# Attention in units of three blocks: a unit's logarithms placed two steps earlier, more of them ahead of the step loop, and the carry factors taken on GpSimd and read from PSUM

**Trace summary.** One profiled execution on the slowest core, in us unless ns is written; L12 is line 12 of the kernel. 1 busy time (PEld: TensorE's weight loads), 2 busy tenths in 40 slices (PEclk: granted clock), 3 DMA queues, 4 the chain that ended last, 5 costly groups with the idle time before them and its releaser, 6 DMA issues. The chain is left out here.

```text
span 921.1 us, 15092 instructions
## 1 busy us (share of the span) xinstructions
PE 851.7 (92%) x5783; PEld 791.2 (86%) x5783; DVE 592.8 (64%) x865; ACT 529.1 (57%) x804; POOL 149.0 (16%) x165
## 2 busy tenths in 40 slices
PE   6689899998997759999995999999999999999998
PEld 4478678777786549999995999999999999999998
DVE  5768788888662766877861665555565555555453
ACT  7676787687553304546542656555555555555554
POOL 2343343325130022332321000000000000000000
PEclk9989989989998869999997999999999999999999
DMA  4332433321313225757722120000100000000000
GB/s 158 133 104 70 138 105 104 104 78 30 126 45 130 95 87 197 274 208 265 259 85 85 52 78 26 26 26 1 45 9 26 27 26 26 27 27 1 26 1 26
DMA packets 27239, 77.36 MB, mean 84 GB/s; under 512 B 3625, under 2 KB 16225, under 8 KB 25121
## 3 DMA queue, kind: packets, MB, share of 16 engines
q1 hardware_dynamic: 24864, 69.33, 22.2%
q0 software_dynamic: 2304, 7.08, 2.3%
HBM read 63.71 MB, written 12.59 MB: 83 GB/s over the span
## 5 line engine op out<-in xcount | busy, mean ns | idle before, releaser
L1699 DVE SCALAR_TENSOR_TENSOR tb<-tb,ps_ffn 128x384 f32<-128x384 f32 x128 | 65.2, 551 | 112.0 <-ACT tb L1648 112.0
L1727 PE MATMUL ps_ffn<-x_hi,w_ffn_hi 128*128 128x384 f32 x384 | 131.8, 343 | 4.5 <-DVE tb L1699 3.0
L1727 PE MATMUL ps_ffn<-w_ffn_hi,g_hi 128*128 128x384 f32 x384 | 132.1, 344 | 0.9 <-DVE g_lo L1707 0.9
L1729 PE MATMUL ps_ffn<-x_hi,w_ffn_lo 128*128 128x384 f32 x384 | 130.6, 340 | 0.0
L1728 PE MATMUL ps_ffn<-x_lo,w_ffn_hi 128*128 128x384 f32 x384 | 130.3, 339 | 0.0
L1729 PE MATMUL ps_ffn<-w_ffn_hi,g_lo 128*128 128x384 f32 x384 | 129.8, 338 | 0.0
L1728 PE MATMUL ps_ffn<-w_ffn_lo,g_hi 128*128 128x384 f32 x384 | 129.6, 338 | 0.0
L1644 ACT ACTIVATE tb<-tb 128x768 f32<-128x768 f32 x64 | 54.1, 846 | 90.9 <-DVE tb L1693 90.9
L1707 DVE TENSOR_TENSOR g_lo<-tb,g_hi 128x768 fp32r<-128x768 f32 x64 | 61.4, 959 | 58.4 <-ACT g_hi L1655 58.4
L1655 ACT ACTIVATE g_hi<-tb 128x768 fp32r<-128x768 f32 x64 | 54.2, 847 | 69.4 <-DVE tb L1699 69.4
L1727 PEld LDWEIGHTS ps_ffn<-x_hi,w_ffn_hi 128*128 128x128 f32 x384 | 72.8, 190 | 7.7 <-DVE tb L1699 5.4
(11 more groups left out here) (218 smaller groups left out, 1855.3 us busy)
## 6 DMA issues: line engine op xcount, KB each, us to landing
w_raw<-w_in SPq DMA_DIRECT2D x16, 1536.0 KB, 6.4
qk<-qk_in SPq DMA_DIRECT2D x24, 384.0 KB, 3.3
v<-v_in SPq DMA_DIRECT2D x24, 192.0 KB, 3.4
x_all<-x_sb SPq DMA_DIRECT2D x4, 1152.0 KB, 4.6
xg<-x_all SPq DMA_DIRECT2D x24, 192.0 KB, 3.0
out<-ob SPq DMA_DIRECT2D x24, 192.0 KB, 1.9
re<-a_re_in SPq DMA_DIRECT2D x7, 576.0 KB, 3.9
im<-a_im_in SPq DMA_DIRECT2D x7, 576.0 KB, 4.9
```

The source lines that it names most:

```text
L1699: dve.scalar_tensor_tensor(t[:, f], t[:, f], 1.0, psH[j % 2][:, f], ALU.subtract, ALU.mult)\
L1727: pe.matmul(out_ap, l_hi, r_hi, start=start, stop=False)
L1729: return pe.matmul(out_ap, l_lo, r_hi, start=False, stop=stop)
```

**Starting point.**

| what | value |
|---|---|
| median of 3 runs | 922.66 us (921.8 to 923.03) |
| the profiled execution's own time / its span | 922.86 us / 921.1 us |
| 60 to 100 us: PE, DVE, ACT busy of 40; granted clock | 34.86, 32.66, 31.14; 0.89 |
| 100 to 140 us: the same | 39.13, 32.10, 29.53; 0.89 |
| 180 to 220 us: the same | 39.13, 34.74, 30.41; 0.91 |
| yT written by ScalarE (once a step, 24 in all) | first 45.1 us, last 286.0 us |
| 100 to 220 us, means: log sum matmul (L653, two a block) | 496 ns |
| decay exponentials (L316, L317, one each a block) | 491 and 485 ns |
| log ratio, tangent, maximum, minimum on DVE | 1348, 1348, 1340, 1338 ns |

**Task.**

```python
mag = sqrt(a_re**2 + a_im**2); scale = minimum(mag, 0.999) / (mag + 1e-6)   # a = scale * (a_re + i a_im)
for t in range(768):                                                       # B=4, H=8, D=48
    S = a[:, :, t, :, None] * S + einsum('bhd,bhe->bhde', k[:, :, t], v[:, :, t])
    y[:, :, t] = einsum('bhd,bhde->bhe', q[:, :, t], real(S))
x = y as 3072 rows of 384
x[rows with x @ w_skip > 0] += gate * relu(x @ w1[e]) @ w2[e]      # best of 8 experts
out = (h * tanh(softplus(h))) @ w_out, h = x @ w_in
```

**Modification.** On VectorE, q and k of a block are decayed by one multiplication of 768 columns (before: q there, k on GpSimd). The products that make a unit's carry factors move to GpSimd; their transpose stays in one of two PSUM places beside the state sums and is read there by the advance, without the copy gT. A unit's Ln and Exp (log_re, log_tan, log_norm), its log ratio and its log sums stand one to two steps earlier, and so do its decays. Ahead of the loop now stand the log norm of unit 2, the log sums and decays of blocks 3 to 5, the carry of unit 1 and log_re of unit 3. In a step with k = 2 the sines are ahead of the evacuations, and the rotation of the next block but one is complete on VectorE in that step (before: its decay there, its turning one step later).

```diff
...
     ps = ctx.enter_context(nc.psum_tensor("ps_att", [P, 8, 512], F32))
-    psP, psG = ps[:, 0, 0:DM], ps[:, 0, DM:512]
+    psP = ps[:, 0, 0:DM]
     psT = [ps[:, 1], ps[:, 2], ps[:, 3]]
     psA = [ps[:, 4], ps[:, 5]]
     psY, psKV = ps[:, 6], ps[:, 7]
+    psG = [ps[:, 7, DM + 32 * i:DM + 32 * (i + 1)] for i in range(2)]
...
                 k_c = qk_t[par][:, 1]
-                pool.wait_ge(qk_in[par], 16 * (n // 2 + 1))
-                pool.wait_ge(e_ok, n + 1)
-                pool.tensor_tensor(k_c, k_c, decay[w % 2][:, r, 1], ALU.mult).then_inc(ke_ok, 1)
...
-                pool.wait_ge(ke_ok, n + 1)
+                pool.wait_ge(qke_ok, n + 1)
                 pool.wait_ge(trig_ok, w + 1)
...
                 k, w = phase(n)
-                if n == 1:
-                    square(3)
-                if k == 1 and n and w + 1 < NU:
-                    square(w + 1)
+                if k == 2 and w + 2 < NU:
+                    square(w + 2)
                 if n + 2 < NT:
                     rotate_k(n + 2)
+                if k == 1 and w < NU:
+                    carry(w)
...
                 if w >= 2 and r == 0:
-                    act.wait_ge(qe_ok, START[w - 1])
-                    act.wait_ge(ke_ok, START[w - 1])
+                    act.wait_ge(qke_ok, START[w - 1])
...
             log_norm(1)
-            inverse_of(2)
+            log_re(2)
             decays(1)
             decays(2)
+            log_tan(2)
+            carry_exp(1)
...
+            absolute(0, slice(0, 1))
             rotation(0)
...
-            absolute(1)
+            absolute(1, slice(0, 2))
             rotation(1)
             act.preload_act_table_set(LOG_EXP)
-            log_tan(2)
-            carry_exp(1)
-
...
+            log_norm(2)
+            evacuate(0, 0)
+            evacuate(0, 1)
+            evacuate(0, 2)
+            decays(UC)
+            evacuate(0, 3)
+            decays(UC + 1)
+            decays(UC + 2)
+            log_re(3)
             for n in range(NT):
                 k, w = phase(n)
...
+                more = n + 1 < NT
+                if k == 0:
                     if w < NU:
...
+                        decays(START[w])
+                    if w + 2 < NU:
+                        log_re(w + 2)
+                    if n:
                         result(n - 1)
...
                     if w < NU:
...
+                        decays(START[w] + 1)
                     if w + 1 < NU:
...
+                        log_tan(w + 1)
+                if k == 1:
+                    if n and w + 1 < NU:
+                        log_norm(w + 1)
+                    if n:
+                        result(n - 1)
                     if w < NU:
                         carry_exp(w)
...
+                        absolute(w, slice(0, 2))
+                if k == 2:
                     if w < NU:
...
+                        absolute(w, slice(2, UC))
                         rotation(w)
...
+                    if n:
+                        result(n - 1)
                     if w + 1 < NU:
                         angle(w + 1)
...
                         act.preload_act_table_set(LOG_EXP)
+                if more:
+                    for u in range(3):
+                        evacuate(n + 1, u)
+                if k == 0 and w < NU:
+                    decays(START[w] + 2)
+                if n == 0:
+                    log_re(4)
+                if n == 1:
+                    log_norm(3)
+                if more:
+                    evacuate(n + 1, 3)
+                if n == 0:
+                    log_tan(3)
+                if k == 1 and w < NU:
+                    act.preload_act_table_set(TRIG)
+                columns(n)
             result(NT - 1)
...
                 dve.wait_ge(th_round, n + 1)
                 dve.tensor_tensor(frac[w % 2][:, r], sums_of(n), turns[n % 2][:], ALU.subtract).then_inc(th_frac, 1)
-            def carry(w):
...
-            def carry_turned(w):
-                rows = LEN[w] - no_carry(w)
-                dve.wait_ge(g_tr, w)
-                dve.tensor_copy(gT[w % 2][:, :, 0:rows], psG[0:2 * D, 0:H * rows].rearrange("p (h g) -> p h g", h=H))\
-                   .then_inc(g_ok, 1)
...
+            def rotate_q(n):
                 par, (w, r) = n % 2, place(n)
                 q_c = qk_t[par][:, 0]
                 dve.wait_ge(qk_in[par], 16 * (n // 2 + 1))
                 dve.wait_ge(e_ok, n + 1)
-                dve.tensor_tensor(q_c, q_c, decay[w % 2][:, r, 0], ALU.mult).then_inc(qe_ok, 1)
-
-            def turn_q(n):
-                par, (w, r) = n % 2, place(n)
-                q_c = qk_t[par][:, 0]
+                dve.tensor_tensor(qk_t[par][:], qk_t[par][:], decay[w % 2][:, r], ALU.mult).then_inc(qke_ok, 1)
                 if n >= 2:
...
-                row = r - no_carry(w)
-                g = gT[w % 2][:, :, row:row + 1].broadcast_to([2 * D, H, D])
+                row, rows = r - no_carry(w), LEN[w] - no_carry(w)
+                g = psG[w % 2][0:2 * D, 0:H * rows].rearrange("p (h g) -> p h g", h=H)[:, :, row:row + 1].broadcast_to([2 * D, H, D])
...
-                dve.wait_ge(g_ok, w)
+                dve.wait_ge(g_tr, w)
                 dve.tensor_tensor(new[:], new[:], g, ALU.mult).then_inc(state_ok, 1)
...
+            wrap(0)
+            rotate_q(0)
+            wrap(1)
+            wrap(2)
+            rotate_q(1)
+            log_mag(2)
             lowest(2)
-            wrap(0)
-            turn_q(0)
-            for n in range(1, UC + 1):
-                wrap(n)
+            log_ratio(2)
+            highest(2)
+            tangent(3)
+            wrap(UC)
             for n in range(NT):
                 k, w = phase(n)
...
                 mask(n)
...
+                if k == 0:
                     if w + 1 < NU:
                         lowest(w + 1)
...
+                if k == 1 and w < NU:
+                    wrap(START[w] + 1)
+                if k == 2:
+                    if n == 1:
+                        log_mag(3)
+                    elif w + 1 < NU:
+                        log_ratio(w + 1)
+                    if w + 2 < NU:
+                        tangent(w + 2)
+                if n % NC < CK:
+                    advance(n)
+                if k == 0 and w + 1 < NU:
+                    log_mag(w + 1)
+                if k == 2 and w + 1 < NU:
+                    highest(w + 1)
+                if n + 2 < NT:
+                    rotate_q(n + 2)
+                if n == 0:
+                    lowest(3)
+                if n == 1:
+                    log_ratio(3)
+                if k == 0 and w < NU:
+                    wrap(START[w])
+                if k == 1 and w < NU:
+                    wrap(START[w] + 2)
         @block.tensor
         def _(pe):
             def log_sums(n):
                 w, r = place(n)
                 pe.wait_ge(logr_ok, w + 1)
...
+                if n > UC:
...
             def angle_sums(n):
                 w, r = place(n)
                 pe.wait_ge(theta_ok, w + 1)
-                pe.wait_ge(e_ok, START[w])
+                pe.wait_ge(e_ok, START[w] + LEN[w])
                 pe.wait_ge(th_frac, n)
-                if r == 0 and w > 2:
-                    pe.wait_ge(g_ok, w - 1)
                 first = n % NC == 0
                 if not first:
...
                 pe.wait_ge(g_pre, w)
-                pe.wait_ge(e_ok, START[w] + LEN[w])
-                pe.wait_ge(th_frac, max(2 * UC, START[w] + LEN[w]))
                 for h in range(H):
-                    mm = pe.transpose(psG[0:2 * D, h * rows:(h + 1) * rows],
+                    mm = pe.transpose(psG[w % 2][0:2 * D, h * rows:(h + 1) * rows],
                                       g_both[0:rows, h].rearrange("p r d -> p (r d)"), ident[0:rows, 0:rows])
                 mm.then_inc(g_tr, 1)
...
-                    log_sums(s + 1)
-                elif k == 0 and w - 1 < NU:
-                    carry_turn(w - 1)
-                elif k == 1 and w < NU:
-                    angle_sums(s + 2)
-                elif k == 2 and w < NU:
-                    log_sums(s + 2)
+                if k == 0 and w < NU:
+                    log_sums(START[w] + 1)
+                if k == 1 and w < NU:
+                    angle_sums(START[w] + 1)
+                if k == 2 and w < NU:
+                    pe.wait_ge(state_ok, kv_index(n))
+                    carry_turn(w)
                 pe.wait_ge(v_in[par], 16 * (n // 2 + 1))
                 if n == 0:
                     pe.wait_ge(th_frac, UC)
                 if c < CK:
-                    pe.wait_ge(kv_read, kv_index(n))
+                    pe.wait_ge(state_ok, kv_index(n))
                     for h in range(H):
                         mm = pe.matmul(psKV[0:2 * D, h * D:(h + 1) * D], krot[par][:, h].rearrange("p r d -> p (r d)"),
                                        v_t[par][:, h * D:(h + 1) * D], start=True, stop=True)
```

(121 more changed lines are left out.)

128 lines of the change are left out of this document (4 added, 124 removed).

**Forecast.** TensorE was taken to bound the attention steps that prepare a unit, at a granted clock of 0.89. The sum was 922.7 - 16 (later steps) + 1 (entry) + 3 (late carry products) = 911 us, range 898 to 927 us.

**After the run.** The edit cost 0.8% of the run time.

The changed kernel takes 928.51 us (median of 6 runs, 927.37 to 932.08) where the kernel before takes 922.71 us in the same session (6 runs, 921.8 to 924.61): ratio 1.008, 95% interval 1.006 to 1.010. It is 5.8 us slower. The profiled execution took 927.87 us, with a span of 926.1 us (before 921.1).

A forecast was written before the change was run, and what follows sets the result against it.

The forecast's parts named there:

- 16 us less for later steps: Attention steps: removing TensorE's wait for the turning of q saves 3.2 us in each of about five groups of three steps.
- 1 us more for the entry: Entry and steps 0 to 5: the longer entry is given back by the early steps, all but about 1 us.
- 3 us more for late carry products: GpSimd's carry products may come late for their transpose, up to 0.5 us a unit, 3 us in all.
- six steps at 10.3 us would give back all but about 1 us: Steps 0 to 5: about 13 us a step before; at 10.3 us they return nearly all the longer entry.
- The first scores were put near 46 us: Entry: first scores expected near 46 us, where they started at 31.15 us before the change.
- the parts named: Entry: log norm, log ratio and three turns of sum, two exponentials and hand-over, about 2 us each, ahead of first scores.
- one wait of TensorE, 1.74 us: Once in three steps TensorE stands 1.74 us behind the carry transposes, until VectorE has turned the next block's q.
- 1.5 us of slow matmuls: Behind that wait the clock has fallen and the next groups are slow: some 1.5 us per three steps.
- VectorE gains little: In three steps the joint decay adds about 1.2 us to VectorE, against 1.7 us of carry products and copy leaving.
- The strongest way to the other side: VectorE and ScalarE cannot keep shorter steps, clock stays low, 15 us of entry return only 10: 928 us; slower 0.23.

**Why the prediction was wrong.**

The forecast was 911 us, which is 16 us less for later steps, 1 us more for the entry and 3 us more for late carry products. The kernel took 928.51 us, against 922.71 us before.

**The main cause is the entry, which the new schedule makes longer and which isn't paid back.** The step that failed was "six steps at 10.3 us would give back all but about 1 us". The end of step 5 came 13.35 us late (120.10 against 106.75 us), not 1 us, and the steps behind it won back only 8.9 us. Two sizes in it were off.

The first size is the start of the loop. The first scores were put near 46 us and came at 54.90 us. The log sums cost 2.7 us each, against about 2 us; the parts named, at about 2 us each, make 10 us of the 15 us forecast, and nothing in the forecast stood for the other 5 us. Not named were these: the first turning starts 4.6 us later behind ScalarE's logarithms; the first evacuation follows it after 9.98 us instead of 0.65 us, because the log norm and a wait of ScalarE for VectorE's sum of the logarithms (2.73 us) now stand ahead of it, which leaves TensorE idle for 8.66 us; and the granted clock is 0.64 from 25 to 50 us, where it was 0.94. The second size is the pace: steps 0 to 5 took 65 us from the first scores on, 10.9 us a step where I had put 10.3 us.

Three runs bear on the entry as the cause. With the new schedule and none of the relief of VectorE (q and k decayed apart, carry products on VectorE) the end of step 5 was 15.6 us late, and the kernel took 926.14 us. With the relief and neither the new schedule nor its entry it was 1.0 us late, and the kernel took 916.39 us. With two cuts in the entry's chain alone (the sum of the logarithms in VectorE's idle time, log sums in three PSUM banks) step 0 ended 6.67 us sooner and the attention 3.78 us; the median, 925.66 us, is lower too, though within the spread of the runs. No run has the new schedule in the loop with the old entry.

**It is the chain, not TensorE's idle time in front of step 0.** With all of step 0 moved ahead of the log sums, step 0 ended 16 us sooner, step 1 only 1.5 us, and the kernel took 930.30 us. The low clock is not what makes the evacuations late: with idle matmuls that held it at 0.95 from 25 to 33 us, instead of 0.60, they began only 0.26 us sooner. What it costs behind them stays open, at most 4.4 us by an estimate from the lengths of the matmuls there. The same run had too many idle matmuls in TensorE's wait, was 4.67 us late at the end of step 0 and 5.08 us at the end of the attention, so that delay was not made up.

**The gain of later steps was mostly clock, and 16 us came near what the schedule alone gives partly by luck.** The forecast took one wait of TensorE, 1.74 us, and 1.5 us of slow matmuls behind it, and counted both in each of about five groups of three steps. Between steps 5 and 23 that wait stands only twice, in steps 11 and 17. In steps 8 and 14 TensorE does not wait there, and its transposes take 1.05 us instead of 0.60 us all the same. With the new schedule alone steps 5 to 23 took 164.8 us instead of 179.2 us, 14.5 us less; 13.0 us of this are TensorE's busy time for the same work (157.84 us instead of 170.79 us, granted clock 1.00 instead of 0.93), and only 1.5 us its idle time. So the standing time was too large in the sum (five times 1.74 us, 8.7 us), and the slow matmuls were too small (five times 1.5 us, 7.5 us); the two errors nearly cancel, 16.2 us against the 14.5 us won. The clock fell in steps without the wait too, and with the new schedule it stayed at 1.00 beside waits of 1.01 and 1.20 us; what lowers it in steps 8 and 14 of the kernel before stays open.

**The term for GpSimd's late carry products was too small: 3 us forecast, 5.6 us measured.** I named the wait, at up to 0.5 us a unit. After step 5 it was 1.07 us three times and 0.46 and 0.45 us once each, and behind two of the long ones TensorE's transposes ran at 1.06 instead of 0.60 us. With the carry products put back on VectorE alone, steps 5 to 23 took 164.7 us instead of 170.3 us, and the kernel 923.66 us instead of 928.51 us. All of the 5.6 us lie in the three stretches with the long wait; 3.0 us are in the first, where the changed kernel is no faster than the kernel before (32.8 and 32.6 us for three steps). The changed kernel kept 8.9 of the 14.5 us.

**"VectorE gains little" was wrong in the old schedule.** I counted busy time: 1.2 us added, 1.7 us taken away in three steps. There the joint decay, the carry products on GpSimd and the factors read from PSUM made the kernel 0.6 per cent faster (916.39 us). The trace shows GpSimd no longer running beside the turning of q that TensorE waits for, whose second product took 0.55 us instead of 1.35 us; which of the three parts of the relief the gain belongs to no run separates. In the new schedule the same turning is not waited for, and the relief has nothing to win: the joint decay moved steps 5 to 23 by 0.03 us, and the carry products on GpSimd cost 5.6 us.

By the medians the steps to the result are these: 922.7 us before; new schedule alone 926.1 us; with the joint decay 923.7 us; with the carry products on GpSimd 928.5 us. The step of 2.4 us between the second and the third is within the spread of their runs. The profiled execution of the new schedule alone is 3.1 us longer than before's, 1.2 us of it at the end of the attention (15.6 us lost up to step 5, 14.5 us won behind it) and 1.9 us in the parts behind, which no edit touches; why stays open.

The strongest way to the other side that I gave ended at 928 us, at 0.23. That it meets the measured time is luck in half: it had the right shape in an entry that comes back only in part, and the wrong one in later steps that get no shorter. They did get shorter, and ran at a granted clock of 0.97 from 110 to 260 us against 0.92 before.

**What to carry to other kernels.**

Price a longer prologue by walking its chain through the queues of all engines, one hand-over after the other, and take "later steps pay it back" only for work that really leaves them: a fixed delay is set against a gain per step, and the 18 steps behind step 5 were too few here. Before multiplying a wait by the number of groups, look for it in each of them. When a change has a schedule part and a relief part that aim at the same wait, run each alone: here the relief alone was 0.6 per cent faster and both together 0.8 per cent slower. Work moved to a slower engine is free only if its result is due later than that engine ends; look at which queue position it gets there.

**What the runs showed of the hardware.**

- The same carry product (3 x 384, two inputs) took 0.99 us on GpSimd and 0.54 us on VectorE. The Trainium skill (GPSIMD Engine Reference, section Engine selection) puts two-input elementwise work on GpSimd at about twice VectorE's time, and advises VectorE for it; this trace agrees, at 1.8 times.
- A product of VectorE (128 x 384, two inputs from SBUF) took 0.55 us with GpSimd idle and 1.35 us when it started beside a running product of GpSimd. The sum of busy times doesn't tell which of the two an instruction that others wait for will take.
- An FP32 matmul stands in the trace as two records: 60 idle matmuls, put into a wait of TensorE in the entry, are 120 records in 13.66 us, 0.23 us for each matmul and 0.11 us for each record. I had sized them by the record, which is why the turning behind them came 6 us late. The log sum of a block is likewise one matmul in two records (0.81 us, or 1.65 us at the low clock). A transpose of these kernels is one record.
- TensorE's clock was worth more here than its waits: the same 1516 to 1518 records took 170.79 busy us at a granted clock of 0.93 and 157.84 us at 1.00.
